# Block with attention, a dense layer and eight routed experts: where GpSimd waits for the landing of an expert tile's store

**Profiler page.** How to read it: one execution, slowest core, us unless ns; L and a number is a source line. 1 busy time by engine, 2 the same in 40 slices (tenths; PEclk the granted TensorE clock), 3 DMA queues, 4 the chain that set the end, 5 groups by cost and what they waited for, 6 DMA issues and landing times.

```text
span 786.9 us, 14905 instructions
## 1 busy us (share of the span) xinstructions
PE 770.8 (98%) x4600; PEld 607.9 (77%) x4601; DVE 500.4 (64%) x1238; ACT 295.9 (38%) x738; POOL 248.0 (32%) x305
## 2 busy tenths in 40 slices
PE   6999999999999999999999999999999999999996
PEld 3666666556888888888888888889998888888885
DVE  5878788886452466656666576654658465665653
ACT  4677677775011120113101211012226165554652
POOL 4776767777850000002000200002221323333332
PEclk9999999999999999999999999999999999999999
DMA  9253345511357320001000010000172466666464
GB/s 197 63 119 92 95 110 119 117 48 42 104 67 2 84 91 0 1 1 54 0 0 0 0 54 1 0 1 1 54 206 76 136 227 213 210 200 214 160 221 141
DMA packets 88154, 69.27 MB, mean 88 GB/s; under 512 B 66962, under 2 KB 66962, under 8 KB 88104
## 3 DMA queue, kind: packets, MB, share of 16 engines
q1 hardware_dynamic: 83192, 62.93, 30.7%
q0 software_dynamic: 3696, 5.38, 2.1%
q10 hardware_dynamic: 1216, 0.30, 0.2%
HBM read 62.97 MB, written 8.84 MB: 91 GB/s over the span
## 4 chain that ended last, share of the span: by engine, by line
PE 73%; DMA 14%; issue 5%; DVE 3%; POOL 2%; POOLq 1%; SPq 0%; DVEq 0%
PE psum L1381 49%; DMA xg<-out_dram,rec_next 7%; PE psum L1351 6%; PE psum L1300 6%; PE psum L1329 6%; DMA out_dram<-y_rows,rec_now 4%; PE psum L1282 2%; DMA out_dram<-y_rows,rec_early 2%; PE psum L1428 1%; PE psum L1491 1%; DVE neg_max L913 1%; POOL rec_next L641 1%; DVE we L1226 1%; PE psum L1432 1%; POOL x_keep L655 1%
## 5 line engine op out<-in xcount | busy, mean ns | idle before, releaser
L811 ACT ACTIVATE g<-psum 128x512 f32<-128x512 f32 (+1 forms) x80 | 44.4, 555 | 306.9 <-PE psum L1381 304.4
L1113 DVE TENSOR_TENSOR g<-psum,g 128x512 f32<-128x512 f32 (+1 forms) x80 | 51.0, 638 | 156.1 <-ACT g L811 154.0
L596 POOL DMA_INDIRECT lists<-rec,slot_i x18 | 19.2, 1069 | 329.9 <-DVE slot_i L1051 326.0
L571 POOL TENSOR_SCALAR probs<-probs,row_inv 128x384 f32<-128x384 f32 (+2 forms) x96 | 98.9, 1039 | 52.9 <-DVE row_inv L920 52.9
L1381 PE MATMUL psum<-x_hi,wi_hi 128*128 128x512 f32 x256 | 100.1, 391 | 0.0
L1381 PE MATMUL psum<-x_hi,wi_lo 128*128 128x512 f32 x256 | 99.7, 389 | 0.0
L1381 PE MATMUL psum<-x_lo,wi_hi 128*128 128x512 f32 (+1 forms) x256 | 99.6, 389 | 0.0
L714 ACT ACTIVATE probs<-psum,neg_max 128x576 f32<-128x576 f32 (+2 forms) x144 | 74.5, 526 | 32.9 <-DVE neg_max L913 31.5
L1143 DVE TENSOR_TENSOR we<-w_half,we x96 | 59.4, 690 | 35.0 <-ACT we L696 35.0
L913 DVE TENSOR_REDUCE neg_max<-psum 128x1 f32<-128x576 f32 (+2 forms) x144 | 63.0, 484 | 15.0 <-PE psum L1329 14.9
L696 ACT ACTIVATE we<-w_half (+1 forms) x112 | 60.1, 620 | 32.6 <-PE psum L1582 28.3
(11 more groups left out here) (237 smaller groups left out, 1492.7 us busy)
## 6 DMA issues: line engine op xcount, KB each, us to landing
w_half<-in_moe_w_dram SPq DMA_DIRECT2D x64, 512.0 KB
out_dram<-x_rows SPq DMA_DIRECT2D x18, 256.0 KB
q_rows<-in_q_dram SPq DMA_DIRECT2D x30, 144.0 KB, 3.0
k_rows<-in_k_dram SPq DMA_DIRECT2D x30, 144.0 KB, 3.2
v_rows<-in_v_dram SPq DMA_DIRECT2D x32, 128.0 KB, 2.3
w_raw<-in_moe_w_in_dram SPq DMA_DIRECT2D x16, 256.0 KB, 3.6
w_raw<-in_moe_w_out_dram SPq DMA_DIRECT2D x16, 256.0 KB, 2.5
wide_x<-w_rows SPq DMA_DIRECT2D x4, 256.0 KB, 5.0
```

The lines of the kernel that those rows point to most:

```text
L571: pool.tensor_scalar(p, p, row_inv[:, j, m:m + 1], None, ALU.mult).then_inc(short_normed, 1)
L1113: dve.tensor_tensor(g_f, h_at(f, first, last), g_f, ALU.subtract).then_inc(g_done, 1)
```

**Timings so far.**

- median of 3 runs (lowest, highest): 788.35 us (788.07, 789.05)
- the profiled execution: time, span: 788.5 us, 786.9 us
- TensorE busy, share of the span: 770.8 us, 98%
- VectorE, ScalarE, GpSimd busy: 64%, 38%, 32%
- mean granted TensorE clock: 0.998
- TensorE's turns of gathered rows begin (last three): 742.52, 754.80, 767.09 us
- TensorE idle before its last second product: 0.54 us, for `y_rows`

**Computes.**

```python
def reference(**kwargs):
    attn_out = _attn_ref(**attn_kwargs)            # block-causal softmax(q k^T) v
    x = attn_out.transpose(0, 2, 1, 3).reshape(B * S, H * D)
    x = _moe_ref(x=x, **moe_kwargs)                # h = x @ w_in; (h - tanh(h)) @ w_out
    return _moe2_ref(x=x, **moe2_kwargs)

def _moe2_ref(x, w_skip, w_gate, w1, w2):
    do_compute = x @ w_skip > 0
    out = x.copy()
    xc = x[do_compute]
    logits = xc @ w_gate
    e_idx = np.argmax(logits, axis=1)
    gate_w = softmax(logits)[arange(len(xc)), e_idx]
    for e in range(E):
        mask = e_idx == e
        h = np.maximum(xc[mask] @ w1[e], 0.0)
        y[mask] = gate_w[mask, None] * (h @ w2[e])
    out[do_compute] = xc + y
    return out
```

**Patch.**

`put` issues the store of tile k and no longer waits for its landing. That wait, with the increment of `y_free` behind it, becomes a function of its own, `stored(k)`. `fetch_next` calls it behind the issue of the next tile's gather and of the list read behind that, and ahead of `keep`, which waits for the gather. Behind the loop `stored` is called for the last store but one ahead of the last store, and for the last store behind it. Buffers, their number and every transfer stay the same.

```diff
@@ def put(k, rows):
                     out=out, out_offset=bass.IndirectOffsetOnAxis(ap=rows.bitcast(U32), axis=0),
                     in_=y_rows[:], in_offset=None, bounds_check=TOK - 1, oob_is_err=False,
                 ).then_inc(y_out, 16)
+
+            def stored(k):
                 wait_apart(pool, y_out, 16 * k + 16)
                 pool.sem_inc(y_free, 1)
 
@@ def fetch_next(j):
                 wait_apart(pool, xe_turned, j + EARLY)
                 wait_apart(pool, kept, j)
                 fetch(j)
+
+                stored(j - 1)
                 keep(j)
 
@@
             with pool.Fori(0, last_tile) as j:
                 fetch_next(j + 3)
                 store(j)
+            stored(last_tile + EARLY - 1)
             store(last_tile)
+            stored(last_tile + EARLY)
             wait_apart(pool, rec_in, 16 * last_tile + 16 * 4)
```

**Forecast.** TensorE was taken to bound the loop at 12.28 us a turn, so only the tail could pay: 788.35 - 1.36 (last result at 780.70 instead of 782.06) gives 787.0 us, between 786.3 and 788.0.

**After the run.** The edit hardly moved the run time (-0.16%).

The kernel after took 787.12 us, median of 20 runs (786.57 to 788.60), against 788.26 us of the kernel before over 20 runs beside it (787.53 to 790.33). The ratio is 0.9984, 95% interval 0.9977 to 0.9991: 1.3 us faster (788.26 x 0.0016), which is clear of zero and under 0.2% by its middle value.

What follows compares the result with a forecast made beforehand.

Steps and rivals of the forecast that it cites:

- TensorE sets the pace: Loop of gathered rows: TensorE's turns come 12.28 us apart without idle, so earlier GpSimd work moves nothing; only the tail pays.
- The last result would be released by the product: Tail, VectorE: last result starts at 780.70 us, 0.39 behind the product, instead of 782.06; 1.36 us off.
- The gather would leave when TensorE's turn is over: GpSimd's last turn: gather released by TensorE's turn, over at 767.69, leaves near 770.0 us, 1.9 us earlier.
- The sum: GpSimd's last gather: about 2.3 us for waits, copy and issue after TensorE's turn ends at 767.69, so near 770.0.
- It would land in about 4.3 us as before: GpSimd's last gather: leaves near 770.0 us, and the store behind its landing leaves near 776.6.
- the store would follow 2.25 us behind the landing: GpSimd's last store but one: 2.25 us behind the gather's landing before; forecast to leave near 776.6 us.
- The store would land in about 3.2 us: Last store but one: 3.19 us to landing before; forecast to leave near 776.6 and land near 779.8 us.
- The margin: Tail: `y_rows` freed at about 780.2 us, before VectorE's start at 780.70; only 0.5 us, so part may be lost.
- The way to slower: Tail: `y_free`, near 772.1 us, over 1.5 us later delays TensorE's last product; 1 us slip gives about 789.4; slower 0.05.
- a late store: Tail before: last store but one landed at 781.64 us, held back by GpSimd's own long chain, delaying VectorE's last result.

**Why the prediction was right.**

The main cause: of the 1.3 us measured, all lies in one wait at the very end. Before, the last tile's result on VectorE began 1.75 us behind the last product, since its one buffer `y_rows` was freed only when the store of the tile before had landed; after, it begins 0.39 us behind it. Three kernels on the chip show it. The kernel before took 789.14 us beside them. With the wait moved in the last turn alone the result began 0.39 us behind the product and the kernel took 787.14 us. With every gather left as late as before and a buffer of its own for the last result, it began 0.30 us behind the product and the kernel took 787.05 us. With the kernel after and 3.87 us of extra copies ahead of the last store but one, it began 1.30 us behind the product and the kernel took 788.79 us. These times agree with the places, but scatter by more than the effect; the places in the last turn carry the argument.

Point by point:

- **TensorE sets the pace, so nothing is won in the loop.** Right. Its turns of gathered rows are 12.28 us apart in both kernels, while GpSimd's gather left 4.80 us behind a turn's beginning before and 2.41 us after. That earliness, turn after turn, bought nothing until the last result.
- **The last result would be released by the product, 0.39 us behind it, which takes 1.36 us off.** Right: 1.75 became 0.39 us in the profiles, and the last store left 1.38 us earlier. The medians of the two kernels differ by 1.14 us, and the ratio of 0.9984 (0.9977 to 0.9991) puts the gain between 0.7 and 1.8 us.
- **The gather would leave when TensorE's turn is over, about 1.9 us earlier.** Right in kind, a little short in size: it left 2.4 us earlier. The sum had 2.3 us from the end of TensorE's turn to the gather's issue; it took 1.8 (770.76 - 768.35 - 0.60).
- **It would land in about 4.3 us as before, and the store would follow 2.25 us behind the landing.** Wrong in size and in what comes last. The earlier gather left ahead of the burst of weights and landed in 2.3 us (DMA share 0.04 or less while it was under way, a share in which a gather's own bytes do not show); then not the gather but VectorE's result released the store, after 2.34 us of idle time. The store left 3.2 us earlier in its turn, where I had reckoned 1.8.
- **The store would land in about 3.2 us.** Wrong too, the other way: it now ran beside the burst (DMA share 0.71 while it was under way) and took 4.3 us (5.7 in the turn before). The two errors nearly cancelled: I had forecast the landing 12.7 us behind the beginning of the last turn, and it was 12.5 (8.18 + 4.3). So the forecast of 1.36 us held in part by luck. The margin, put at 0.5 us, came out at about 0.7 by an estimate: landing at 780.8, 0.42 us from there to a result that waits for it (782.06 - 781.64 before), and the result at 781.94.
- **The way to slower, the buffer freed too late behind the gather and the list read.** It did not come. The gather's and list read's issue ended 4.14 us behind the turn's beginning (771.91 + 0.58 - 768.35), 2.35 us ahead of the result that needs the buffer.

What my sum took as given, a late store, has a cause of its own that I had not named: traffic. Before, gather and store together took 7.4 to 7.5 us in each of the last seven turns whatever the share of each, and the store landed 2.2 to 2.3 us behind the beginning of TensorE's turn. The eighth expert's weights, which VectorE never splits, were loaded in the last two turns. With that load left out and the order of before kept, the gather that had taken 4.50 us took 2.2, GpSimd's next gather waited for TensorE, and the last result began 0.40 us behind the product, as after the change. The stores of those turns took 2.8 and 3.1 us, hardly less than before (3.00 and 3.19). So the late store needed both: GpSimd waiting for a landing ahead of the next gather, and a burst that held the gather up. The Trainium skill ("DMA: Bandwidth & Descriptors", Anatomy of one DMA) puts a GpSimd transfer at 2.0 us and bytes over 436 GB/s; for these 128 rows of 2 KB that is an estimate of 2.6 us. The traces agree within 0.5 us where the weights are away (gathers of 2.2 and 2.3 us, stores of 2.6 to 3.1), and beside the weights they show up to 5.2 us for a gather and 6.0 for a store.

A reading to keep: the row of a gather or store on GpSimd shows 1.0 to 1.6 us in every kernel here, whether the rows landed after 2.3 or after 5.7 us. That is as the Trainium skill has it ("Perfetto Trace Analysis", Summary: the profiler window per engine type), where the window of such a DMA leaves out the data movement. Only the time to landing, and what the next copy waited for, told the two apart.

What stays open: why a load of attention comes late in some executions and why products behind it took 1.97 us in place of 1.08 in the profiled execution after. Together they moved the whole rest by about 1.3 us there, as much as the change itself. Open too is how gather and store came to the same sum turn after turn before; the runs show only that it ended when the weights were left out.

**What to carry to other kernels.**

Where one engine is busy without a gap, as TensorE in this loop, helpers that run ahead gain nothing there; look for what they change behind the last turn, where nothing hides a wait. A wait for a store's landing between two tiles can be moved behind the next load's issue, or the last tile can be given a buffer of its own: here both bought about 1.4 us in the trace (the last store left 1.38 and 1.48 us earlier in the turn). Compare such small gains by intervals from a common event near the end, as the first 25 us alone moved the total by as much here.

**What the runs showed of the hardware.**

- The same gather of 128 rows of 2 KB took 2.2 to 2.3 us to land on quiet DMA engines and up to 5.2 us beside the weights' burst; a store took 2.6 to 3.1 us quiet and up to 6.0 us beside it. Leaving 2.4 us earlier in the last turn, the gather took 2.3 us in place of 4.31, and the store behind it 4.3 in place of 3.19.
- A chain of transfers that wait for each other's landing can keep the pace of another engine without waiting for it: seven turns in a row before, gather plus store was 7.4 to 7.5 us, with single gathers from 4.25 to 5.15 us, and GpSimd's 4.8 us between them filled TensorE's 12.28. Without the last weights GpSimd waited for TensorE at its next gather. That the burst set this pace is argued from these two, not shown.
